# Attention pairs ahead of two MLP blocks: a new order of VectorE's work per pair, and GpSimd pools the queries and keys of every other later pair

**Profiler page.** One profiled execution on the slowest core, in us unless ns is written; L12 is line 12 of the kernel. 1 busy time (PEld: TensorE's weight loads), 2 busy tenths in 40 slices (PEclk: granted clock), 3 DMA queues, 4 the chain that ended last, 5 costly groups with the idle time before them and its releaser, 6 DMA issues.

```text
span 726.5 us, 12383 instructions
## 1 busy us (share of the span) xinstructions
PE 717.5 (99%) x5035; PEld 632.7 (87%) x5038; DVE 296.6 (41%) x534; ACT 232.9 (32%) x531; POOL 174.9 (24%) x246
## 2 busy tenths in 40 slices
PE   8899999999999999999999999999999999999998
PEld 4788888988888888888888888888888888888887
DVE  6899984211221122111221122111393756649291
ACT  4677763111201121011210120101282735537270
POOL 7889879960000000000000004343100000000000
PEclk9999999999999999999999999999999999999999
DMA  9866524540000000000000001210001000010101
GB/s 352 282 211 232 214 84 112 137 115 1 1 0 1 1 0 1 1 1 0 1 1 0 1 1 48 68 45 15 0 1 43 10 27 27 1 52 2 53 0 53
DMA packets 17191, 39.87 MB, mean 55 GB/s; under 512 B 2032, under 2 KB 4592, under 8 KB 17136
## 3 DMA queue, kind: packets, MB, share of 16 engines
q1 hardware_dynamic: 17136, 39.09, 16.4%
HBM read 34.35 MB, written 4.72 MB: 54 GB/s over the span
## 4 chain that ended last, share of the span: by engine, by line
PE 98%; DVE 1%; issue 1%; ACT 0%
PE ps L496 28%; PE ps L498 28%; PE ps L497 28%; PE ps L605 3%; PE ps L561 2%; PE ps L512 1%; PE ps L525 1%; PE ps L591 1%; PE ps L665 1%; PE ps L535 1%; PE ps L627 1%; PE ps L572 1%; PE ps L544 1%; PE ps L506 1%; PE ps L577 1%
## 5 line engine op out<-in xcount | busy, mean ns | idle before, releaser
L1034 DVE SCALAR_TENSOR_TENSOR h_lo<-ps,h_hi 128x462 fp32r<-128x462 f32 (+1 forms) x80 | 51.1, 639 | 314.7 <-ACT h_hi L844 314.7
L844 ACT ACTIVATE h_hi<-ps 128x462 fp32r<-128x462 f32 (+1 forms) x80 | 44.5, 557 | 336.8 <-PE ps L498 336.8
L496 PE MATMUL ps<-x_hi,wa_a 128*128 128x462 f32 (+1 forms) x320 | 119.6, 374 | 0.0
L497 PE MATMUL ps<-x_lo,wa_a 128*128 128x462 f32 (+1 forms) x320 | 119.4, 373 | 0.0
L498 PE MATMUL ps<-h_hi,wb 128*128 128x462 f32 (+1 forms) x320 | 119.2, 373 | 0.0
L498 PE MATMUL ps<-x_hi,wa_a 128*128 128x462 f32 (+1 forms) x320 | 119.2, 372 | 0.0
L496 PE MATMUL ps<-h_hi,wb 128*128 128x462 f32 (+1 forms) x320 | 119.1, 372 | 0.0
L497 PE MATMUL ps<-h_lo,wb 128*128 128x462 f32 (+1 forms) x320 | 118.6, 371 | 0.0
L439 POOL CAST wa_a<-stage 128x512 fp32r<-128x512 f32 x16 | 9.8, 614 | 296.1 <-PE ps L498 296.1
L496 PEld LDWEIGHTS ps<-x_hi,wa_a 128*128 128x128 f32 x320 | 60.4, 189 | 7.1
L497 PEld LDWEIGHTS ps<-x_lo,wa_a 128*128 128x128 f32 x320 | 60.5, 189 | 6.8
(11 more groups left out here) (104 smaller groups left out, 1040.1 us busy)
## 6 DMA issues: line engine op xcount, KB each, us to landing
stage<-w_slots SPq DMA_DIRECT2D x48, 256.0 KB, 2.7
qk<-qk_t SPq DMA_DIRECT2D x16, 586.0 KB, 4.7
vg<-v_grp SPq DMA_DIRECT2D x16, 384.0 KB, 5.7
vw<-v_win SPq DMA_DIRECT2D x16, 320.0 KB, 3.0
out_t<-ostage SPq DMA_DIRECT2D x12, 231.0 KB, 2.0
out_t<-ostage SPq DMA_DIRECT2D x4, 230.5 KB, 2.0
out_t<-ostage SPq DMA_DIRECT2D x4, 230.0 KB, 2.1
um<-u_mix SPq DMA_DIRECT2D x1, 320.0 KB, 8.3
```

The costliest lines, as they stand in the source:

```text
L496: t.matmul(dst, w_lo, a_hi, start=start, stop=False)
L497: t.matmul(dst, w_hi, a_lo, start=False, stop=False)
L844: a.activation(h_hi[:, m % 4, 0:TILES[tile]], h_ps(m, TILES[tile]), ACT.Relu).then_inc(hhi_ready, 1)
L1034: v.scalar_tensor_tensor(h_lo[:, m % 4, 0:w], h_ps(m, w), 0.0, h_hi[:, m % 4, 0:w].bitcast(F32), ALU.max, ALU.subtract).then_inc(hlo_ready, 1)
```

**Timings so far.**

| what | value |
|---|---|
| median of 3 runs | 728.59 us |
| the profiled execution | 728.35 us, span 726.5 us |
| TensorE busy (matmul) | 717.5 us, 99% of the span |
| VectorE busy | 296.6 us, 41% of the span |
| GpSimd busy | 174.9 us, 24% of the span |
| granted TensorE clock | 1.00 in every stretch |
| one round, 39.16 to 45.72 us | 6.56 us: TensorE busy 6.46, VectorE 6.46, ScalarE 4.63, GpSimd 5.53 |
| one round, 72.00 to 78.77 us | 6.77 us: TensorE busy 6.67, VectorE 6.52, ScalarE 5.11, GpSimd 6.09 |
| one round, 92.16 to 98.73 us | 6.57 us: TensorE busy 6.47, VectorE 6.47, ScalarE 4.63, GpSimd 5.19 |
| TensorE's weight loads of the token transposes, idle before them, 46 to 98 us | 1.8 us in 8 rounds |

**Computes.**

```python
q_d = q.reshape(B, H, Sd, 4, D).mean(axis=3)          # k_d, v_d likewise: pooled by 4
out_up = np.repeat(sm_attn(q_d, k_d, v_d), 4, axis=2)  # pooled attention
scores = where(abs(i - j) < 4, scale * q @ k.T, -1e9)  # banded local attention
out_local = softmax(scores) @ v
x = (out_up + out_local)                               # (B, S, 512) as features of all heads
h = (x.transpose(0, 2, 1) @ U) @ V                     # rank 32, over tokens
u = x + h.transpose(0, 2, 1)
x = u + relu(u @ w_ch1) @ w_ch2
h = relu(x @ w_in); gate = sigmoid(conv3(h)); out = (h * gate) @ w_out
```

**Patch.** VectorE: `less_maxima` always follows `local_maxima`; the second `add_mix` goes ahead of `pooled_maxima`; `pool_qk` goes ahead of the guarded sums; `store_pair` of pair n-2 becomes last (before, from round 5 on, it stood ahead of the reciprocals and of `pool_qk`). GpSimd pools the queries and keys of pairs 6, 8, 10, 12 and 14 as well as 1 and 2, and its first weight splits are spread over other rounds. The low part of the first `x` tile is made by VectorE in rounds 11 and 13, two chunks each, where GpSimd made one chunk in each of rounds 11 to 14. TensorE makes the pooled scores ahead of the pooled transposes from round 5 on, and ScalarE copies the transposed pooled probabilities behind the local exponentials in rounds 4 to 15.

```diff
@@ -43,7 +43,7 @@
 VC = 2 * HD + HD
 NP = BATCH * PAIRS
 RING = 3
-EARLY = (1, 2)
+BY_POOL = (1, 2, 6, 8, 10, 12, 14)
 DM = HEADS * HD
 KC = DM // 128
 RANK = 32
@@ -63,7 +63,7 @@
 MASKED = -1e9 / SCALE
 TAPS = 3
 STAGES = 4
-SPLIT_AT = (4, 5, 6, 7, 8, 9, 10)
+SPLIT_AT = (5, 7, 9, 11, 13, 14, 15)
 ROUND_AT = 10
 COPIES = 4
 W_ORDER = ([("w1", m) for m in range(8)] + [("w2", m) for m in range(8)]
@@ -163,7 +163,7 @@
         vm_made = sem("vm_made")
         qk_halved = sem("qk_halved")
         qk_pooled = sem("qk_pooled")
-        qk_pooled_early = sem("qk_pooled_early")
+        qk_pooled_by_pool = sem("qk_pooled_by_pool")
         v_halved = sem("v_halved")
         v_pooled = sem("v_pooled")
         sl_ready = sem("sl_ready")
@@ -273,10 +273,10 @@
 
         def wait_qk_pooled(engine, n):
 
-            if n in EARLY:
-                engine.wait_ge(qk_pooled_early, n)
+            if n in BY_POOL:
+                engine.wait_ge(qk_pooled_by_pool, BY_POOL.index(n) + 1)
             else:
-                engine.wait_ge(qk_pooled, n + 1 if n == 0 else n + 1 - len(EARLY))
+                engine.wait_ge(qk_pooled, n + 1 - sum(m < n for m in BY_POOL))
 
         block = ctx.enter_context(nc.Block())
 
@@ -325,8 +325,8 @@
                     load_qk(n + 1)
                     load_vg(n + 1)
                 load_vw(n)
-                if n in (6, 7, 8, 9):
-                    load_stage(n - 2)
+                if n in (8, 10, 12, 14):
+                    load_stage(n // 2)
             sp.dma_start(taps[:], conv_w).then_inc(taps_loaded, 16)
             for n in range(8, len(W_ORDER)):
                 load_stage(n)
@@ -372,16 +372,17 @@
             def pool_qk(n):
                 r = n % RING
                 pool.wait_ge(qk_loaded[r], 16 * (n // RING + 1))
-                if n >= 2:
-                    pool.wait_ge(qk_pooled_early, n - 1)
+                done = BY_POOL.index(n)
+                if done >= 1:
+                    pool.wait_ge(qk_pooled_by_pool, done)
                 tok = qk[:, r, :, FACTOR - 1:FACTOR - 1 + SEQ].rearrange("p a (g f) -> p a g f", f=2)
                 g.tensor_tensor(qk1[:], tok[:, :, :, 0], tok[:, :, :, 1], ALU.add).then_inc(qk_halved, 1)
-                pool.wait_ge(qk_halved, n)
+                pool.wait_ge(qk_halved, done + 1)
                 if n >= 2:
                     pool.wait_ge(sd_ready, n - 1)
                 two = qk1[:].rearrange("p a (g f) -> p a g f", f=2)
                 g.tensor_tensor(qkd[:, n % 2, :, :], two[:, :, :, 0], two[:, :, :, 1],
-                                ALU.add).then_inc(qk_pooled_early, 1)
+                                ALU.add).then_inc(qk_pooled_by_pool, 1)
 
             def pool_values(n):
                 r = n % RING
@@ -426,12 +427,6 @@
                     g.tensor_tensor(vm4[low, :], vm[low, :], vm4[low, :].bitcast(F32),
                                     ALU.subtract).then_inc(vm_made, 1)
                 pool.wait_ge(vm_made, 2)
-
-            def residual_x(k):
-
-                pool.wait_ge(xhi_ready, k + 1)
-                g.tensor_tensor(x_lo[:, k, 0:TILES[0]], xt[:, k, 0:TILES[0]], x_hi[:, k, 0:TILES[0]].bitcast(F32),
-                                ALU.subtract).then_inc(xlo_ready, 1)
 
             def split_weights(n):
                 slot = w_slot(W_ORDER[n])
@@ -453,14 +448,14 @@
                 normalise_local(n)
                 if n + 1 < NP:
                     pool_values(n + 1)
+                if n >= 1 and n + 2 in BY_POOL:
+                    pool_qk(n + 2)
                 if n == 2:
                     round_mix()
                 if n == 3:
                     residual_mix()
                 if n in SPLIT_AT:
                     split_weights(SPLIT_AT.index(n))
-                if ROUND_AT < n <= ROUND_AT + KC:
-                    residual_x(n - ROUND_AT - 1)
 
 
             normalise_pooled(NP - 1)
@@ -686,9 +681,11 @@
                     mix_down(n - 4)
                 if n >= 5:
                     mix_up(n - 5, 0)
+                if 5 <= n < NP:
+                    pooled_scores(n)
                 if n >= 2:
                     pooled_transposes(n - 2)
-                if n < NP and n != 2:
+                if n < 5 and n != 2:
                     pooled_scores(n)
                 if n >= NP:
                     hidden(0, n - NP, (KC - 1,))
@@ -852,8 +849,9 @@
                     local_exponentials(n)
                 if n >= 4:
                     round_z(n - 4)
-                if 2 <= n < NP + 2:
-                    copy_pooled(n - 2)
+                if not 4 <= n < NP:
+                    if n >= 2:
+                        copy_pooled(n - 2)
                 if n >= NP:
                     relu(0, n - NP)
                 if n == ROUND_AT:
@@ -968,11 +967,13 @@
                 dve.wait_ge(sd_ready, n + 1)
                 v.tensor_reduce(nmaxd, sd, AX_X, ALU.max).then_inc(dmax_ready, 1)
 
-            def guarded_sums(n):
-
+            def local_sums(n):
                 dve.wait_ge(lexp_ready, n + 1)
                 v.tensor_reduce(sums[:, n % 2, 0:NW, 0], pl[:, n % RING, :].rearrange("p (w k) -> p w k", k=KW), AX_X,
                                 ALU.add).then_inc(lsum_ready, 1)
+
+            def guards(n):
+
                 dve.wait_ge(lsum_ready, n + 1)
                 if n >= 1:
                     dve.wait_ge(dexp_ready, n)
@@ -1045,37 +1046,32 @@
             for n in range(NP + 2):
                 if n < NP:
                     local_maxima(n)
+                    less_maxima(n)
                 if n == NP:
                     last_reciprocals()
                 if n >= 5:
                     add_mix(n - 5, 0)
-                if n == 4:
-                    less_maxima(n)
                 if n >= 4:
                     residual_z(n - 4)
-                if n < NP and n != 4:
-                    less_maxima(n)
                 if n == 3:
                     dve.wait_ge(consts_made, 5 + BATCH)
                     store_pair(0)
-                if n < NP:
-                    pooled_maxima(n)
                 if n >= 5:
                     add_mix(n - 5, 1)
                 if n < NP:
-                    guarded_sums(n)
+                    pooled_maxima(n)
+                    local_sums(n)
                 if n >= NP:
                     residual_h(0, n - NP)
-                if n < 5:
+                if n + 1 < NP and n + 1 not in BY_POOL:
+                    pool_qk(n + 1)
+                if n < NP:
+                    guards(n)
                     reciprocals(n)
-                    if n + 1 not in EARLY:
-                        pool_qk(n + 1)
-                if 3 <= n < NP + 2:
+                if n >= 3:
                     store_pair(n - 2)
-                if 5 <= n < NP:
-                    reciprocals(n)
-                    if n + 1 < NP:
-                        pool_qk(n + 1)
+                if n in (ROUND_AT + 1, ROUND_AT + 3):
+                    residual_x(0, 0, (n - ROUND_AT - 1, n - ROUND_AT))
             residual_h(0, 2)
             residual_z(NP - 2)
             add_mix(NP - 3, 0)
```

**After the run.** The kernel now needs 0.92% more time.

The changed kernel takes 735.07 us (median of 6 runs, 733.72 to 735.54), the kernel before 728.13 us in the same session (6 runs, 727.95 to 728.83): the ratio is 1.0092, with a 95% interval of 1.0079 to 1.0105, so it is slower by about 6.9 us.

A forecast was written before the change was run, and what follows sets the result against it. It took VectorE's row up to the store to bound five rounds and TensorE's work to limit gains elsewhere: +2.5 + 0.8 - 0.6, less some 0.5, stated as about +1.9 us, so 730.3 us, between 727.0 and 732.2.

The forecast's parts named there:

- by perhaps 0.4 us more each: Rounds 12 and 14: delay from the low parts of x put on VectorE in rounds 11 and 13, perhaps 0.4 us each.
- +1.9 us: Whole kernel: the forecast net change, about 1.9 us slower, giving 730.3 us.
- +2.5 + 0.8 - 0.6 - 0.5: Terms: rounds 6, 8, 10, 12, 14; low parts of x; six other rounds' gain; first and two longer rounds' gain.
- about 7.05 us from product to product: Rounds 6, 8, 10, 12, 14: time between down-mixing products, 0.5 us more than before.
- about 0.1 us each: The other six rounds: each gains about 0.1 us, with query and key pooling off VectorE.
- the new place of the pair's store: VectorE: store now behind pooling, and the next down-mixing product waits for it; 0.5 us more in five rounds.
- about 0.2 us: TensorE's only waiting in a round from round 5, ahead of token transposes; limits the gain to about 0.1 to 0.2 us.
- GpSimd has room, and the MLP blocks don't change: GpSimd has room for the pooling, 1.8 us where it split a weight before; MLP blocks stay unchanged.
- The forecast's rival: Store ready in time, TensorE alone sets rounds, about 6.39 us in 11 rounds: 726.2 us; faster by over 0.2% had chance 0.23.

**Why the prediction gave the right side and too small a loss.**

**The main cause: four subtractions on VectorE that collide with GpSimd.** A round is counted here from one start of the down-mixing product (`mix_down`) on TensorE to the next. The change moved the low parts of the first `x` tile (`x_lo = x - x_hi`) from GpSimd to VectorE, two in round 11 and two in round 13. The prediction said that this would delay the rounds behind them, 12 and 14, "by perhaps 0.4 us more each". That is the step that failed, in its size: rounds 11 and 12 took 16.41 us together and rounds 13 and 14 16.40, where the pairs ahead of them took 13.57, so 2.83 us more each, 5.7 in all of the 6.9 us. With the four subtractions put back on GpSimd and all else as changed, the kernel took 729.72 us in place of 735.07; in the kernel before, this move alone made 734.83 us out of 728.56. With 2.83 in place of 0.4 for each pair, the +1.9 us that the prediction forecast become 1.9 + 4.9 = 6.8 us, and 6.9 were measured. (Its terms as written, +2.5 + 0.8 - 0.6 - 0.5, add up to 2.2 rather than 1.9, and the sum is then 7.1; either way the subtractions are what it lacked.)

**Why they are so long.** One of them takes 0.63 us where GpSimd rests. In round 11 the two ended 2.69 us after the first began, and GpSimd's division beside them took 1.73 us in place of 1.26, its addition behind it 1.39 in place of 1.00. The times fit, to about 0.15 us, engines that wait for whole instructions of each other, though no run shows the lock itself: the first subtraction, begun at 80.35 us, ended at 81.43, 0.62 us after GpSimd's short operation gave way to the next at 80.81; the second ended at 83.04, 0.50 us behind the end of GpSimd's division at 82.54. What is shown is that GpSimd's work causes it: with GpSimd held until the two were done, and VectorE's work unchanged, all four took 0.63 us and the kernel 730.36 us. In this part of the kernel the subtraction is the only large VectorE operation that reads two operands from SBUF. The mixing sums and the other subtractions read one of theirs from PSUM, and keep their times beside GpSimd: a later subtraction of the same 128x462 elements, with one input in PSUM, took 0.64 us beside a GpSimd subtraction that kept its 1.27. The Trainium skill states the rule, in "SBUF — State Buffer", section "Who interferes with whom": a VectorE instruction with two SBUF inputs contends with a GpSimd instruction that reads SBUF, and the port pair that the two share is an exclusive lock. The trace agrees, by the numbers above. The prediction gave no working for its 0.4 us, and named no wait between VectorE and GpSimd.

**What the delay costs beyond itself.** The 2.83 us of a pair of rounds split, as an estimate from the runs, into about 0.5 us for the two subtractions at their own price (14.08 us for the pair with GpSimd held, against 13.57), about 1.5 us for the collision (2.69 against 1.18 us for two) and about 0.8 us for TensorE's clock. TensorE stood 1.85 us for VectorE, and soon after it started again its granted clock was 0.50 for some 3 us: the local outputs that take 0.91 us took 1.37. With matmuls of zeros in the wait the clock stayed at 1.00 and such a pair of rounds took 0.77 us less; the whole kernel took 733.68 us, though its interval overlaps that of the changed kernel. The Trainium skill's "TensorE: Matmul & The Clock Gate", section "What's actually happening", says that the throttled clock is the default and activity releases it, and the trace agrees: the clock fell behind a wait and was back at 1.00 after TensorE had worked on. The prediction had no term for the clock.

**The even rounds: right in size.** It forecast "about 7.05 us from product to product" for the rounds in which VectorE still pools queries and keys, from a row of VectorE's operations that starts with the second mixing sum (the second half of the mix added to `xt`) and ends with the store (the two outputs of a pair added into `xt`), for which the next round's down-mixing product waits. Measured were 7.09 us, with a wait of 0.52 us for the store. It forecast that the odd rounds gain "about 0.1 us each": they took 6.48 us where they took 6.57.

**The even rounds: only half right in the reason.** The prediction laid the loss on "the new place of the pair's store", behind the pooling. With the store put ahead of the pooling again the even round did fall to 6.41 us, but the odd round behind it rose to 7.15, and the pair stayed at 13.56 us (730.19 us in all). The other part is the second mixing sum ahead of the pooled maxima: VectorE waits there for TensorE's second up-mixing product, in the changed kernel 0.50 us in the even round and 0.49 in the odd one, and TensorE in turn waits for what VectorE does behind it. With the store and that sum both back in their places a pair took 13.04 us and the kernel 727.90. The sum put back alone was not run, so what each of the two places costs without the other isn't shown. The wait of "about 0.2 us" that TensorE had ahead of the token transposes was bought off with a longer one on VectorE.

**Right: GpSimd has room, and the MLP blocks don't change.** In the changed kernel no wait of a matmul in the attention is put down to GpSimd (though what VectorE runs beside a busy GpSimd has its price, as above), and the loss at round 15 (7.25 us) is, to 0.3 us, the loss at the end (6.94).

**The other side.** The forecast's rival, every round at TensorE's own 6.39 us, showed in single rounds (6.41 us in round 13 of the changed kernel) and at most in two running (6.42 and 6.41 in rounds 13 and 14, with the store put ahead); no run kept it throughout.

**What to carry to other kernels.**

Before an operation moves between GpSimd and VectorE, look at where its operands lie: a VectorE operation with both in SBUF took 0.63 us here while GpSimd stood and 1.38 in the mean beside its work, so its price is read from a row in which GpSimd is as busy as it will be. Where two engines both run at their limit, moving a wait from one to the other is judged over a whole pair of rounds; a sum that is put earlier to serve one engine can make the other wait. A wait of TensorE of nearly 2 us can cost the clock of the work behind it as well (some 0.8 us here), so it isn't priced by its length alone.

**What was not expected of the hardware.**

Holding GpSimd for 2.07 us in each of two rounds made the kernel faster by 4.7 us, since two instructions of each engine were no longer stretched by 0.4 to 1.1 us where they met, and TensorE no longer lost its clock behind them. TensorE's clock fell to 0.50 after one wait of 1.85 us in a stretch in which it had been busy, and stayed there for some 3 us. And TensorE sometimes stands 1.3 to 2.1 us in the middle of a group of matmuls for nothing that the trace names: 2.13 us in the profiled run of the kernel with its wait filled, and 1.94 and 1.27 us in that of the kernel with the store ahead; those runs were 2 to 3 us above their medians. The clock fell to 0.50 behind the stand of 2.13 us, but stayed at 1.00 behind that of 1.94, so the length of a wait alone doesn't tell. In the three stands the DMA engines were busy at a share of 0.89 to 0.99 (323 to 397 GB/s); the changed kernel shows 0.99 at 90 to 91 us with TensorE busy throughout, so the cause stays open.
